# A hash-bucket attention mask from 64 one-hot rows instead of weighted bit rows

### Which function is being tuned?

```python
q_bits = (einsum('bhsd,dk->bhsk', q, proj) > 0)      # 6 sign bits per token
k_bits = (einsum('bhsd,dk->bhsk', k, proj) > 0)
q_bucket = sum(q_bits * 2**arange(6)); k_bucket = sum(k_bits * 2**arange(6))
mask = q_bucket[..., :, None] == k_bucket[..., None, :]
scores = where(mask, q @ k.T / 8, -1e9)
scores = scores - max(scores, -1)
attn = exp(scores); attn = attn / (sum(attn, -1) + 1e-9)
out = attn @ v
```

### What does the change do?

The six sign bits (`bits`, now 1 or 0) are multiplied on TensorE with a weight matrix that puts the bucket number of each token into 64 rows per head; VectorE compares each row with its own number. `in_bucket` (queries) is 1 where equal, `out_of_bucket` (keys) is 2^64 where not equal. The operands' second halves are thus 64 rows in place of 12, and the second matmul of a score tile contracts over 128 rows in place of 76. A row's minimum goes straight to the exponential as its bias, with the constant scale -1; `exp_inputs` is gone. The sum's 1e-9 is added on GpSimd in place of VectorE. The preparations of the next pair stand at other steps, with three more uses of the bank ring.

```diff
-    PENALTY = float(2 ** 30)
+    PENALTY = float(2 ** 64)
...
-        PREPARED = 2
+        PREPARED = 3
...
-        EXTRA = {-8: ("out", -3), -6: ("prep", 0), -4: ("prep", 1), -2: ("out", -2), 0: ("prep", 2), 2: ("prep", 3),
-                 4: ("out", -1), 5: ("xT", 0), 6: ("bits", 0), 8: ("bits", 1), 9: ("xT", 1), 10: ("out", 0)}
+        EXTRA = {-8: ("out", -3), -6: ("prep", 0), -4: ("prep", 1), -3: ("prep", 2), -2: ("out", -2), 0: ("prep", 3),
+                 2: ("bits", 0), 3: ("bits", 1), 4: ("out", -1), 5: ("bucket", 0), 6: ("xT", 0), 7: ("bucket", 1),
+                 8: ("bucket", 2), 9: ("xT", 1), 10: ("out", 0)}
+        BUCKET_COLS = [[(0, 0, BANK)], [(0, BANK, S), (1, 0, S - BANK)], [(1, S - BANK, S)]]
...
                     if h == 0:
-                        wait(sp, bits_done, 2 * (p + 1))
+                        wait(sp, bucket_done, 3 * (p + 1))
                     for dst, src in (
-                            (qk[h][64:KB, QHB, :], bits[32 * h:32 * h + BR, :]),
-                            (qk[h][64:KB, KLB, :], bits[64 + 32 * h:64 + 32 * h + BR, :])):
+                            (qk[h][64:128, QHB, :], in_bucket[rows, :]),
+                            (qk[h][64:128, KLB, :], out_of_bucket[rows, :])):
                         move(dst, src).then_inc(done, 16)
...
+            def denominator(p, u):
+                g = 4 * p + u
+                pool.wait_ge(exp_done, HT * (g + 1))
+                wait(pool, inv_done, g - 1)
+                nc.gpsimd.tensor_tensor(denom[:, u % 2, :], row_sum[:, HT * (u % 2):HT * (u % 2 + 1)],
+                                        eps[:].to_broadcast([P, HT]), ALU.add).then_inc(den_done, 1)
...
+            def bucket_products(p, i, dst):
+                pe.wait_ge(bits_done, 2 * (p + 1))
+                if isinstance(p, int) and p == 0:
+                    pe.wait_ge(consts_made, 2)
+                at = 0
+                for side, c0, c1 in BUCKET_COLS[i]:
+                    last = mm(bank(dst)[:, at:at + c1 - c0], bucket_sum[:, side], bits[:, c0:c1], True, True)
+                    at += c1 - c0
+                last.then_inc(bucket_ready, 1)
...
-                    kr = P if start else KB
                     for c0, c1 in ((0, BANK), (BANK, S)):
-                        last = mm(dst[:, c0:c1], qk[h][0:kr, qs, rows], qk[h][0:kr, ks, c0:c1], start, not start)
+                        last = mm(dst[:, c0:c1], qk[h][:, qs, rows], qk[h][:, ks, c0:c1], start, not start)
...
             def exp_tile(p, n):
                 slot = n % 6
-                act.wait_ge(args_done, NQ * p + n + 1)
+                act.wait_ge(min_done, NQ * p + n + 1)
                 wait(act, t_ready, NS * p + 6 * (n // HT) - 6)
-                wait(act, inv_done, 4 * p + n // HT - 1)
-                nc.scalar.activation(prob[:, slot, :], score[n % 2], ACT.Exp, bias=exp_args[:, slot, 1:2],
-                                     scale=exp_args[:, slot, 0:1],
+                wait(act, den_done, 4 * p + n // HT - 1)
+                nc.scalar.activation(prob[:, slot, :], score[n % 2], ACT.Exp, bias=row_min[:, slot:slot + 1], scale=-1.0,
                                      accum_out=row_sum[:, slot:slot + 1]).then_inc(exp_done, 1)
...
-                nc.vector.tensor_scalar(bits[:, HALF * i:HALF * (i + 1)], bank(src, HALF), bit_limit[:], bit_value[:],
-                                        ALU.is_le, ALU.mult).then_inc(bits_done, 1)
+                nc.vector.tensor_scalar(bits[:, HALF * i:HALF * (i + 1)], bank(src, HALF), 0.0, None,
+                                        ALU.is_gt).then_inc(bits_done, 1)
+            def bucket_rows(p, i, src):
...
+                for side, c0, c1 in BUCKET_COLS[i]:
+                    x = bank(src)[:, at:at + c1 - c0]
+                    if side == 0:
+                        last = nc.vector.tensor_scalar(in_bucket[:, c0:c1], x, bucket_of_row[:], None, ALU.is_equal)
+                    else:
+                        last = nc.vector.tensor_scalar(out_of_bucket[:, c0:c1], x, bucket_of_row[:], PENALTY,
+                                                       ALU.not_equal, ALU.mult)
...
-            def exp_inputs(p, n):
-                slot = n % 6
-                dve.wait_ge(min_done, NQ * p + n + 1)
-                wait(dve, exp_done, NQ * p + n - 5)
-                nc.vector.scalar_tensor_tensor(out=exp_args[:, slot, :], in0=row_min[:, slot, 1:2].to_broadcast([P, 2]),
-                                               scalar=PENALTY / 2, in1=row_min[:, slot, :], op0=ALU.is_lt,
-                                               op1=ALU.mult).then_inc(args_done, 1)
```

More of the change, by code:

```diff
@@ L58, in attention_mlp_kernel @@
     U_t = U.rearrange("(t p) r -> p t r", p=P)
-    BR = 2 * NB
-    TINY = 2.0 ** -126
+    NBUCKETS = 2 ** NB
+    assert D + NBUCKETS == P
     RC = DM // FT
     CONST_DMAS = 8 * 16
-    KB = 64 + BR
     with ExitStack() as ctx:
@@ L122, in attention_mlp_kernel @@
         bits = sb(a_only, "bits", [P, S], F32R)
+        in_bucket = sb(a_only, "in_bucket", [P, S], F32R)
         v_split = [sb(a_only, f"v_split{h}", [P, ST, 2 * D], F32R) for h in range(2)]
@@ L131, in attention_mlp_kernel @@
         proj_part = sb(a_only, "proj_part", [P, 2, NB], F32R)
-        row_min = sb(a_only, "row_min", [P, 6, 2])
-        exp_args = sb(a_only, "exp_args", [P, 6, 2])
+        row_min = sb(a_only, "row_min", [P, 6])
         row_sum = sb(a_only, "row_sum", [P, 6])
@@ L136, in attention_mlp_kernel @@
         inv_denom = sb(a_only, "inv_denom", [P, 2, HT])
-        bit_value = sb(a_only, "bit_value", [P, 1])
-        bit_limit = sb(a_only, "bit_limit", [P, 1])
+        eps = sb(a_only, "eps", [P, 1])
+        bit_weight = sb(a_only, "bit_weight", [P, 4])
+        bucket_of_row = sb(a_only, "bucket_of_row", [P, 1])
         a_only.close()
+        gx_flat = gx[:].rearrange("p b n -> p (b n)")
+        out_of_bucket = gx_flat[:, 0:S]
+        bucket_sum = gx_flat[:, S:S + 2 * P].rearrange("p (c n) -> p c n", c=2)
         b_only = ExitStack()
@@ L187, in attention_mlp_kernel @@
         bits_done = sem("bits_done")
+        bucket_ready = sem("bucket_ready")
+        bucket_done = sem("bucket_done")
         qk_ready = [sem(f"qk_ready{h}") for h in range(2)]
@@ L190, in attention_mlp_kernel @@
         min_done = sem("min_done")
-        args_done = sem("args_done")
         exp_done = sem("exp_done")
@@ L296, in has @@
             kind, i = use
-            absent = {"weights": i < 0, "out": i < 0, "prep": i < PREPARED, "xT": True, "bits": False}
-            return not (first and absent[kind]) and not (last and kind in ("prep", "bits"))
+            absent = {"weights": i < 0, "out": i < 0, "prep": i < PREPARED, "xT": True, "bits": False, "bucket": False}
+            return not (first and absent[kind]) and not (last and kind in ("prep", "bits", "bucket"))
         def ring_bank(*use):
@@ L305, in released @@
             return {"weights": (pt_lo, NS * p + i + 1), "prep": (prep_lo, 4 * (p + 1) + i + 1),
-                    "bits": (bits_done, 2 * (p + 1) + i + 1), "out": (on_copied, 4 * p + i + 1),
+                    "bits": (bits_done, 2 * (p + 1) + i + 1), "bucket": (bucket_done, 3 * (p + 1) + i + 1),
+                    "out": (on_copied, 4 * p + i + 1),
                     "xT": (xt_copied, 2 * (p - 1) + i + 1)}[kind]
@@ L316, in bank_free @@
             if first:
-                return [(prep_lo, 5), (prep_lo, 6), (bits_done, 2)][k % len(RING)]
+                return prep_lo, 5 + k % len(RING)
             return released(p - 1, *USES[k])
@@ L468, in _ @@
                                     pattern=[[-1, P]], channel_multiplier=1).then_inc(ident_ready, 1)
[L471 to L478, removed]
             own(nc.gpsimd.memset(xT[:, 0, :, 0:1], 0.0))
-            own(nc.gpsimd.memset(row_min[:, :, 0:1], -1.0))
             nc.gpsimd.memset(proj_split[:].bitcast(F32), 0.0).then_inc(consts_made, 1)
+            own(nc.gpsimd.memset(eps[:], 1e-9))
+            own(nc.gpsimd.memset(bit_weight[:], 0.0))
+            for j in range(NB):
+                own(nc.gpsimd.affine_select(out=bit_weight[:], in_=bit_weight[:], compare_op=ALU.not_equal,
+                                            fill=float(2 ** j), base=-j, pattern=[[-32, 4]], channel_multiplier=1))
+            for h in range(2):
+                own(nc.gpsimd.iota(bucket_of_row[64 * h:64 * h + 64, :], pattern=[[0, 1]], base=0,
+                                   channel_multiplier=1, allow_small_or_imprecise_dtypes=True))
+            nc.gpsimd.tensor_tensor(bucket_sum.rearrange("p c (h n) -> p (c h) n", h=2),
+                                    bit_weight[:].unsqueeze(2).to_broadcast([P, 4, NBUCKETS]),
+                                    ones[:].unsqueeze(2).to_broadcast([P, 4, NBUCKETS]),
+                                    ALU.mult).then_inc(consts_made, 1)
             def split_v(p, h, n, first=False):
@@ L504, in split_b_weights, with normalise @@
```

(62 more changed lines are left out.)

### Where does the old version spend its time?

One profiled execution on the slowest core, in us unless ns is written; L12 is line 12 of the kernel. 1 busy time (PEld: TensorE's weight loads), 2 busy tenths in 40 slices (PEclk: granted clock), 3 DMA queues, 4 the chain that ended last, 5 costly groups with the idle time before them and its releaser, 6 DMA issues.

```text
span 776.1 us, 12647 instructions
## 1 busy us (share of the span) xinstructions
PE 731.4 (94%) x3996; PEld 649.3 (84%) x3996; DVE 430.1 (55%) x787; ACT 328.3 (42%) x712; POOL 203.3 (26%) x198
## 2 busy tenths in 40 slices
PE   6789999999999999999999987999999999999998
PEld 6588887878888878988888866889889898989897
DVE  2698989898988986455464677632231131113112
ACT  1578788887878886343342421211111111111110
POOL 2243425244252485000000348559000000000000
PEclk9699999999999999999999998999999999999999
DMA  5685654546564500000001023122120010001001
GB/s 124 133 200 133 143 122 112 115 109 138 129 136 115 117 2 1 1 0 6 1 0 59 0 71 104 50 79 82 41 81 1 1 57 25 0 0 41 1 1 41
DMA packets 58351, 49.94 MB, mean 64 GB/s; under 512 B 33872, under 2 KB 48720, under 8 KB 57296
## 3 DMA queue, kind: packets, MB, share of 16 engines
q1 hardware_dynamic: 58320, 49.53, 25.2%
HBM read 23.57 MB, written 3.15 MB: 34 GB/s over the span
## 4 chain that ended last, share of the span: by engine, by line
PE 79%; DVE 6%; SPq 5%; issue 5%; DMA 3%; ACT 2%; ACTq 0%; DVEq 0%; POOL 0%; POOLq 0%
PE psum L609 70%; PE psum L625 7%; SPq L325 5%; DVE chunks L1095 3%; DMA chunks<-bits 3%; DVE row_min L1121 1%; PE psum L692 1%; PE psum L789 1%; DVE k L1230 1%; ACT chunks L923 1%; ACT x L942 1%; ACT oT L915 1%; ACT chunks L915 0%; DVE denom L1140 0%; DVE exp_args L1128 0%
## 5 line engine op out<-in xcount | busy, mean ns | idle before, releaser
L609 PE MATMUL psum<-chunks 128*128 128x512 f32 (+4 forms) x1200 | 259.4, 365 | 10.7 <-DVE chunks L1095 5.5
L609 PEld LDWEIGHTS psum<-chunks 128*128 128x128 f32 (+1 forms) x1200 | 217.5, 193 | 37.1 <-DVE chunks L1095 6.4
L1316 DVE SCALAR_TENSOR_TENSOR al<-psum,ah 128x384 fp32r<-128x384 f32 x64 | 35.6, 557 | 198.0 <-ACT ah L1075 198.0
L609 PE MATMUL psum<-uTh,chunks 128*128 128x384 f32 x512 | 141.6, 339 | 0.0
L1075 ACT ACTIVATE ah<-psum 128x384 fp32r<-128x384 f32 x64 | 31.5, 492 | 230.1 <-PE psum L609 230.0
L609 PE MATMUL psum<-chunks,v_split 128*128 128x384 f32 x384 | 113.5, 377 | 12.4 <-ACT oT L915 8.6
L609 PE MATMUL psum<-chunks,ah 128*128 128x512 f32 x384 | 121.9, 399 | 0.0
L1095 DVE TENSOR_TENSOR chunks<-psum,chunks 128x384 fp32r<-128x384 f32 x208 | 111.0, 552 | 14.1 <-ACT chunks L915 12.5
L625 PE MATMUL psum<-ident,x 128*128 128x128 f32 x672 | 109.3, 278 | 6.7 <-DVE chunks L1103 3.3
L942 ACT ACTIVATE x<-psum,exp_args 128x768 f32<-128x768 f32 x96 | 96.3, 1003 | 25.8 <-DVE exp_args L1128 25.7
L1121 DVE TENSOR_REDUCE row_min<-psum 128x1 f32<-128x768 f32 x96 | 91.4, 952 | 21.8 <-PE psum L609 21.6
(11 more groups left out here) (79 smaller groups left out, 632.5 us busy)
## 6 DMA issues: line engine op xcount, KB each, us to landing
chunks<-chunks SPq DMA_DIRECT2D x16, 576.0 KB
raw<-in_moe_w_ch_dram SPq DMA_DIRECT2D x32, 256.0 KB, 2.7
chunks<-chunks SPq DMA_DIRECT2D x16, 384.0 KB
x<-in_q_dram SPq DMA_DIRECT2D x16, 192.0 KB, 2.9
x<-in_k_dram SPq DMA_DIRECT2D x16, 192.0 KB, 3.6
vn<-in_v_dram SPq DMA_DIRECT2D x16, 192.0 KB, 3.5
chunks<-chunks SPq DMA_DIRECT2D x16, 192.0 KB
out_dram<-res SPq DMA_DIRECT2D x12, 256.0 KB, 2.1
```

The source lines that it names most:

```text
L609: return nc.tensor.matmul(dst, a, b, start=start, stop=stop)
L1316: nc.vector.scalar_tensor_tensor(out=al[:, f % 2, :], in0=bank(f % 2, HALF), scalar=0.0, in1=ah[:, f % 2, :].bitcast(F32), op0=ALU.max, op ...
```

### What were the times without the change?

| | before |
|---|---|
| time, median of 3 runs | 777.37 us (776.32 to 778.9) |
| span of the profiled execution | 776.1 us |
| busy over the span: TensorE / VectorE / ScalarE / GpSimd | 94% / 55% / 42% / 26% |
| stretch 170 to 320 us (attention): TensorE, VectorE, ScalarE, GpSimd busy of 150 us | 139.64, 125.70, 115.80, 68.94 us |
| stretch 0 to 40 us (start): TensorE busy | 28.90 us |
| stretch 320 to 780 us (MLPs): TensorE busy of 460 us | 443.49 us |
| copies into `qk`, KB per head | 576 + 384 + 192, and bits 36 + 36 |
| the same issue of SyncE (L325) in two rounds of the chain | starts at 122.96 and 157.60 us |

### Did it help?

The edit cost 2.8% of the run time.

| | before | after |
|---|---|---|
| time, median | 777.43 us | 800.17 us (796.56 to 800.74) |
| ratio, 95% interval | | 1.0283 (1.0264 to 1.0301) |
| span of the profiled execution | 776.1 us | 799.0 us |
| busy TensorE / VectorE / ScalarE / GpSimd, us | 731.4 / 430.1 / 328.3 / 203.3 | 740.9 / 409.5 / 324.4 / 210.4 |
| granted clock 100 to 260 us, share of full | 1.00 | 0.94 |

The change made the kernel 2.8% slower. Up to the second pair's copy it loses 3.6 us (56.00 - 52.40), and in each of six rounds 3.5 us, 21.0 us together. By the eighth copy the kernel is 24.6 us behind; 1.7 us come back by the end (the spans differ by 22.9 us).

The account below looks back on a forecast made before the run. TensorE is fullest, but a loop through the second head's copy closes each 34.6 us round. 1.6 + 0.7 - 0.9 = 1.4 us per round, 10 us over about seven, plus 3 us at the start: 790 us, range 779 to 801.

Parts of the forecast that it names:

- The copy's term: Second head's copy in each round: transfer growing from 1,224 to 1,536 KB adds an estimated 1.6 us per round.
- The gain's term: VectorE's lighter load and the shorter path from minimum to exponential: 0.9 us of gain allowed per round.
- The bucket work's term: Bucket products on TensorE: four matmuls the size of a score tile's four, adding 0.7 us per round.
- The start: Ahead of the first score tile, compares and wider copies with nothing to overlap: some 3 us more, an estimate.
- The way to the other side: Wider copies land no later; 1.5 us less idle per round against 0.7 us new matmuls: 772 us; chance of faster 0.15.

### Why was the prediction right in sign and range, and too small in size?

The prediction was 790 us, in a range of 779 to 801; measured were 800.17 us.

The measured time lies 0.8 us inside the end of the range. That the range held it is in part luck: no term of the sum stands for TensorE's clock.

**The main cause: the second head's copy, which sits in a loop that closes each round.** The last score tile of a pair lets this copy start; behind its landing ScalarE prepares the next pair; that leads on to the next last score tile. The prediction said that ScalarE already waits 1.5 us in each round for the copy, and that mask copies of 192 KB in place of 36 KB would lengthen that wait. This was right: the copy landed later, the wait grew from 1.50 to 3.81 us, TensorE's gap behind it from 0.3 to 3.07 us, and in that gap TensorE's clock fell to half. Three runs divide the loss of 22.7 us. With seven idle matmuls per round in the gap (their output is read by nobody) the clock stayed at 1.00 and the changed kernel took 791.7 us: the clock was 8.5 us. With the mask copies narrowed to the old 36 KB as well, and five idle matmuls, it took 785.3 us: the width of the copies was 6.4 us. The other 7.9 us over the kernel before lie mostly in the way from the copy's landing to the next copy, which takes 27.47 us per round in place of 26.32. The wide copies alone, put into the kernel before, cost 13.2 us with the fall of the clock that they brought (791.01 against 777.81 us).

Both ways out of the wait work. Freeing the preparation from the mask copies, by a semaphore of their own, gave back 19.5 us with nothing of the change's work left out (780.72 us); moving the first preparation two steps later gave back 18.3 us (781.85 us). These two take away more than the wider copies had added, so they don't measure what the width costs.

**The sum, term by term.** Predicted per round were 1.6 us for the wider copy, 0.7 for the bucket products and -0.9 for the lighter VectorE: 1.4 us. Measured were 3.5 us. The round splits at the moment at which ScalarE starts behind the copy (means of six rounds, read from the timelines of SyncE and ScalarE; of five in the last row):

| kernel | copy's issue to ScalarE's start | ScalarE's start to next issue | clock |
|---|---|---|---|
| before | 8.33 us | 26.32 us | 1.00 |
| changed | 9.68 us | 28.47 us | falls |
| changed, seven idle matmuls | 9.64 us | 27.46 us | 1.00 |
| changed, narrow copies, five idle matmuls | 8.61 us | 27.47 us | 1.00 |
| changed, separate semaphores | 7.56 us | 27.46 us | 1.00 |
| before, no exp_inputs, denominators on GpSimd | 8.33 us | 26.13 us | 1.00 |

**The copy's term** was about right: predicted 1.6 us, and the copy lands 9.61 us after its issue in place of 8.25, 1.36 us later.

**The gain's term failed.** The 0.9 us was taken off as if the saving and the copy's delay added up with opposite signs. They don't: a saving between the copy's issue and the wait for its landing only brings ScalarE to that wait sooner. In the changed kernel it arrived 0.94 us sooner (5.89 us after the issue in place of 6.83). On the kernel before, moving the denominators to GpSimd on top of leaving exp_inputs out let the wait grow from 1.6 to 2.4 us and gave nothing (774.79 against 774.0 us, one fall of the clock in it). Behind the wait the two savings together shorten the round by 0.2 us (26.32 to 26.13). With less wait the gain was larger: once the mask copies had their own semaphore, leaving exp_inputs out brought 775.11 us down to 769.97, where it had brought 776.94 down to 774.0.

**The bucket work's term was too small.** Where the wait binds, the stretch behind it is 1.3 us longer (27.46 against 26.13) at full clock, not 0.7. These are the bucket products, the compares and the new steps of the preparations together. With the mask semaphore and the later preparations the changed kernel has rounds of 34.10 us, the kernel before with its mask semaphore and without exp_inputs 33.78 us: there the same work costs only about 0.3 us net.

**The missing term: TensorE's clock.** The prediction had TensorE idle and nothing else. With the gap of 3.07 us in each round the granted clock was 0.50 (1.2 GHz) for over three microseconds; the mean from 100 to 260 us was 0.94. It costs 1.0 us per round (28.47 against 27.46) and 8.5 us in all, over a third of the loss. A mechanism of this size should have been among the terms as soon as the forecast lengthened a gap in every round. So the measured round is 1.35 + 1.3 - 0.2 + 1.0 = 3.5 us longer.

**The start.** Some 3 us were predicted ahead of the first score tile. The loss up to the second pair's copy is 3.6 us (56.00 against 52.40), but the first score tile starts only 0.9 us later (20.41 against 19.54 us); the rest comes after it, in a stretch where TensorE waits 2.47 us for a load of q that it does not wait for in the kernel before. The size was right, the place was not.

**The way to the other side** (wide copies that land no later, with the saved work as gain) did not happen for the copies. Leaving out exp_inputs alone was worth 3 us.

**What stays open.** The 1.3 us per round behind the wait were not divided between the bucket work and the steps of the preparations. Two of the compares stand in the changed kernel's chain of waits, which points to the bucket work. Moving the preparations to later steps, beside separate semaphores, brought 780.72 down to 774.74 us, which points to the steps.

### What carries over to other kernels?

Before a saving is subtracted from a delay, look whether both lie between the same issue and the same wait: then the saving only lengthens the wait, and it counts again once the wait is taken away. A buffer that is copied and then overwritten should be released by a semaphore of exactly those copies that read it; here one more semaphore per head was worth 19.5 us in the changed kernel and 1.8 us in the kernel before. And where a forecast puts a gap of a few microseconds into every round of TensorE, price the half clock behind the gap as well as the gap.

### What did the runs show of the hardware?

- The fall of the clock is no sharp function of the gap before it. In the kernel before without exp_inputs and with the denominators on GpSimd it fell behind a gap of 1.66 us and stood behind gaps of 1.67 and 1.73 us. Across kernels it fell behind a gap of 1.40 us (wide copies in the kernel before) and stood with gaps of 1.4 to 1.6 us behind seven idle matmuls. With gaps of 1.9 us in each round (narrow copies in the changed kernel) the mean over 160 us was 0.93.
- An exponential over 128 x 768 takes 910 to 915 ns with the constant scale and 1,002 to 1,005 ns with the scale from a tile. The Trainium skill, "ScalarE: Activation LUTs", section "What ACT_TABLE_LOAD costs", gives about 93 ns for each such operand; these traces agree, with 87 to 95 ns between the two.
- A VectorE TENSOR_SCALAR on 128 x 384 from PSUM took 558 ns with constants and 672 ns with two operands from a tile. The compares with one such operand took 747 ns on 512 and 476 ns on 256 columns, and a multiplication by a constant in the same instruction added nothing (744 and 477 ns).
- A float32 matmul of 128 x 128 by 128 columns took 0.23 us in a row of 26 (5.97 us) and 0.25 us in a row of seven (1.73 us), and leaves two records; three transposes of the same shape follow each other in 0.33 us, with one record each.
